# First expert's weight split in a fused attention, dense and expert kernel: from GpSimd in four chunks to ScalarE and VectorE in eight pieces

### Which function is being tuned?

```python
x = attention(q, k, v, proj)                 # bucketed softmax attention, 2 x 8 heads, 768 tokens
h = x @ w_in                                 # dense stage: 1536 x 512 @ 512 x 2048
x = (h * np.clip(h + 3.0, 0.0, 6.0) / 6.0) @ w_out          # 1536 x 2048 @ 2048 x 512
...                                          # router: noisy logits, two of 8 experts for each token
for e in range(E):                           # experts: w1[e] is 512 x 1024, w2[e] is 1024 x 512
    for k in range(2):
        mask = top2[:, k] == e
        h = np.maximum(x[mask] @ w1[e], 0.0)
        out[mask] += top2_w[mask, k, None] * (h @ w2[e])
```

### Which lines change?

The four GpSimd splits and their semaphores go. Expert 0 is treated like the others: eight pieces, loaded by SyncE in steps 2, 3, 4, 5, 14, 15, 16 and 17 of the dense stage; ScalarE makes the high part and VectorE the low part at the end of their instructions for steps 4, 5, 14, 15, 16, 17, 30 and 31. The numbers of the pieces of the other experts shift by eight.

```diff
+        FIRST_LOADS = {(0, 2): 0, (0, 3): 1, (0, 4): 2, (0, 5): 3, (0, 14): 4, (0, 15): 5, (1, 0): 6, (1, 1): 7}
+        FIRST_SPLITS = {(0, 4): 0, (0, 5): 1, (0, 14): 2, (0, 15): 3, (1, 0): 4, (1, 1): 5, (1, 14): 6, (1, 15): 7}
...
-            def load_chunk(n):
-                src, c = chunks[n]
-                if n >= 2:
-                    sp.wait_ge(first_ready, n - 1)
-                sp.dma_start(stage[n % 2].rearrange("p (c n) -> p c n", c=c), src).then_inc(stage_loaded[n % 2], 16)
-
             def load_piece(k):
-                e, i = 1 + k // PIECES, k % PIECES
+                e, i = divmod(k, PIECES)
+                if k >= 4:
+                    sp.wait_ge(piece_low, k - 3)
                 dst = piece[k % 4] if i < 4 else piece[k % 4].rearrange("p (c n) -> p c n", c=2)
                 sp.dma_start(dst, piece_of(e, i)).then_inc(piece_loaded[k % 4], 16)
...
-                if f is not None and f >= 2 and group == 0 and f < 6:
-                    if f == 2:
+                if (group, f) in FIRST_LOADS:
+                    if (group, f) == (0, 2):
                         sp.wait_ge(zero_filled, 16 * 2 * BODIES)
                         sp.wait_ge(x0_low, 2 * PAIRS)
                         sp.wait_ge(out_zeroed, 16 * 2 * BODIES)
-                    load_chunk(f - 2)
+                    load_piece(FIRST_LOADS[group, f])
...
-            def split_chunk(n):
-
-                base = weights_at(0, 2 * (n // 2)) + (n % 2) * (EW // 2)
-                high, low = experts[:, base:base + EW // 2], experts[:, base + EW:base + EW + EW // 2]
-                pool.wait_ge(stage_loaded[n % 2], 16 * (n // 2 + 1))
-                nc.gpsimd.tensor_scalar(high, stage[n % 2], 1.0, 0.0, ALU.mult, ALU.add).then_inc(chunk_high, 1)
-                pool.wait_ge(chunk_high, n + 1)
-                nc.gpsimd.tensor_tensor(low, stage[n % 2], high.bitcast(FP32), ALU.subtract) \
-                    .then_inc(first_ready, 1)
-
-            for n in range(4):
-                split_chunk(n)
...
+            def high_piece(k):
+
+                e, i = divmod(k, PIECES)
+                act.wait_ge(piece_loaded[k % 4], 16 * (k // 4 + 1))
+                at = piece_at(e, i, 0)
+                nc.scalar.copy(experts[:, at:at + EW // 4], piece[k % 4]).then_inc(piece_high, 1)
...
                     relu(n + 1, i + 1)
                     high_g(n + 1, i + 1)
+                if (group, f) in FIRST_SPLITS:
+                    high_piece(FIRST_SPLITS[group, f])
...
+            def low_piece(k):
+
+                e, i = divmod(k, PIECES)
+                dve.wait_ge(piece_high, k + 1)
+                high, low = (experts[:, piece_at(e, i, part):][:, 0:EW // 4] for part in range(2))
+                nc.vector.tensor_tensor(low, piece[k % 4], high.bitcast(FP32), ALU.subtract).then_inc(piece_low, 1)
...
                     copy_gate((group - 1) * GT + f - 2)
+                if (group, f) in FIRST_SPLITS:
+                    low_piece(FIRST_SPLITS[group, f])
...
-                    pe.wait_ge(*((first_ready, 2) if e == 0 else (piece_low, (e - 1) * PIECES + 4)))
+                    pe.wait_ge(piece_low, e * PIECES + 4)
...
-                pe.wait_ge(*((first_ready, 3 + f // 4) if e == 0 else (piece_low, (e - 1) * PIECES + 5 + f // 2)))
+                pe.wait_ge(piece_low, e * PIECES + 5 + f // 2)
```

More of the change, by code:

```diff
@@ L174, in build @@
             hT_h = sb("hT_h", [P, 2, CAP], FP32R, phase)
-        stage = [stage_all[:, i * EW // 2:(i + 1) * EW // 2] for i in range(2)]
         piece = [stage_all[:, i * EW // 4:(i + 1) * EW // 4] for i in range(4)]
@@ L274, in build @@
         high_scattered = sem("high_scattered")
-        stage_loaded = [sem(f"stage_loaded{i}") for i in range(2)]
-        chunk_high = sem("chunk_high")
-        first_ready = sem("first_ready")
         piece_loaded = [sem(f"piece_loaded{i}") for i in range(4)]
@@ L578, in moe1_step @@
                         sp.wait_ge(out_zeroed, 16 * 2 * BODIES)
-                    load_chunk(f - 2)
+                    load_piece(FIRST_LOADS[group, f])
             over_moe1(sp, moe1_step)
             sp.wait_ge(gate_copied, NT)
-            sp.wait_ge(first_ready, 4)
-            for k in range(4):
+            for k in range(PIECES, PIECES + 4):
                 load_piece(k)
@@ L591, in _ @@
                 if e >= 1:
-                    for k in range(PIECES * e, PIECES * e + 4):
-                        sp.wait_ge(piece_low, k - 3)
+                    for k in range(PIECES * (e + 1), PIECES * (e + 1) + 4):
                         load_piece(k)
@@ L597, in _ @@
                 load_rows(e + 1)
-                for k in range(PIECES * e + 4, PIECES * e + 8):
-                    sp.wait_ge(piece_low, k - 3)
+                for k in range(PIECES * (e + 1) + 4, PIECES * (e + 2)):
                     load_piece(k)
@@ L987, in relu_high @@
                 nc.scalar.activation(hidden(n)[0], banks[:, n % 2, 0:CAP], ACT.Relu).then_inc(h_high, 1)
[L989 to L994, removed]
             def y_copy(e):
@@ L1010, in _ @@
                 if e + 1 < NE:
-                    high_piece(n)
+                    high_piece(n + PIECES)
                 if f == ECH - 1 and e + 1 < NE:
@@ L1341, in _ @@
                         pe.wait_ge(h_low, EU - ECH + f + 1)
-                        pe.wait_ge(piece_low, (NE - 2) * PIECES + 5 + f // 2)
+                        pe.wait_ge(piece_low, (NE - 1) * PIECES + 5 + f // 2)
                     high, low = (experts[:, weights_at(NE - 1, 2 + part) + f * DM:][:, 0:DM] for part in range(2))
@@ L1652, in relu_low @@
                     .then_inc(h_low, 1)
[L1654 to L1659, removed]
             def y_copy(e):
@@ L1710, in _ @@
                 if e + 1 < NE:
-                    low_piece(n)
+                    low_piece(n + PIECES)
                 if f == ECH - 1 and e + 1 < NE:
```

### What does the profiler show before the change?

The page is one execution under the profiler, slowest core; times in us unless marked ns, Lnnn a source line. Parts: engine busy times, 40 slices in busy tenths (PEclk is TensorE's granted clock), DMA queues, the critical chain, the costliest instruction groups (busy, mean ns, idle before and its releaser), DMA issues.

```text
span 918.9 us, 13766 instructions
## 1 busy us (share of the span) xinstructions
PE 830.1 (90%) x4600; PEld 763.7 (83%) x4600; DVE 530.1 (58%) x1007; ACT 424.4 (46%) x814; POOL 321.3 (35%) x385
## 2 busy tenths in 40 slices
PE   1799999999988799999999991199999999999994
PEld 1699999999976688888888881199999999999982
DVE  1699999999957755445544445045454554545520
ACT  0588888978852344444443431034333343433310
POOL 6587788877535600000000002700422313223131
PEclk9999999999999999999999996599999999999997
DMA  5767798776255432223222303643754646546020
GB/s 158 184 190 209 197 261 219 211 207 168 93 176 178 142 91 92 92 91 91 92 92 89 95 11 138 243 151 112 222 156 157 197 144 214 160 149 194 27 79 27
DMA packets 60040, 133.34 MB, mean 145 GB/s; under 512 B 9400, under 2 KB 12728, under 8 KB 59984
## 3 DMA queue, kind: packets, MB, share of 16 engines
q1 hardware_dynamic: 52016, 114.20, 42.4%
q0 software_dynamic: 7680, 18.18, 6.0%
q10 hardware_dynamic: 288, 0.25, 0.1%
HBM read 80.87 MB, written 27.40 MB: 118 GB/s over the span
## 4 chain that ended last, share of the span: by engine, by line
PE 85%; DVE 5%; DMA 3%; POOL 2%; issue 2%; SPq 2%; ACT 1%; POOLq 0%; DVEq 0%
PE banks L1042 76%; PE banks L1079 7%; PE banks L1284 1%; PE banks L1271 1%; DMA wi_raw<-in_moe_w_in_dram 1%; DVE wo_l L1388 1%; SPq L428 1%; DVE wi_l L1388 1%; DMA xs<-x_sorted 1%; POOL x_sorted L790 1%; DVE g_l L1388 1%; PE banks L1198 0%; DMA k_lm<-bits 0%; POOL k_lm L642 0%; DMA x_sorted<-x_all,sl_lo 0%
## 5 line engine op out<-in xcount | busy, mean ns | idle before, releaser
L1042 PE MATMUL banks<-xT_h,experts 128*128 128x400 f32 x512 | 144.3, 346 | 1.2 <-DVE xT_l L1388 1.2
L1042 PE MATMUL banks<-hT_h,experts 128*128 128x400 f32 x448 | 120.1, 349 | 0.0
L807 POOL DMA_INDIRECT out_dram<-y_sb,put_at x32 | 41.3, 1290 | 199.6 <-DVE y_sb L1700 148.9
L1427 DVE TENSOR_SCALAR_CACHE_REDUCE probs<-banks 128x768 f32<-128x768 f32 x96 | 91.9, 957 | 24.2 <-PE banks L1042 20.8
L857 ACT ACTIVATE probs<-probs,neg_max 128x768 f32<-128x768 f32 x96 | 91.2, 950 | 28.9 <-DVE probs L1427 28.0
L790 POOL DMA_INDIRECT x_sorted<-x_all,sl_lo x12 | 12.0, 1003 | 257.1 <-DVE sl_hi L1628 253.8
L866 ACT CAST pT_h<-banks 128x384 fp32r<-128x384 f32 x192 | 83.0, 484 | 35.9 <-PE banks L1079 35.6
L1388 DVE SCALAR_TENSOR_TENSOR pT_l<-banks,pT_h 128x384 fp32r<-128x384 f32 x192 | 97.1, 547 | 4.2 <-ACT pT_h L866 3.7
L987 ACT ACTIVATE hT_h<-banks 128x400 fp32r<-128x400 f32 x56 | 28.3, 505 | 151.4 <-PE banks L1042 151.4
L1042 PEld LDWEIGHTS banks<-xT_h,experts 128*128 128x128 f32 x512 | 96.2, 190 | 1.6 <-DVE xT_l L1388 1.5
L1650 DVE SCALAR_TENSOR_TENSOR hT_l<-banks,hT_h 128x400 fp32r<-128x400 f32 x56 | 32.2, 574 | 105.2 <-ACT hT_h L987 105.2
(11 more groups left out here) (202 smaller groups left out, 1852.2 us busy)
## 6 DMA issues: line engine op xcount, KB each, us to landing
stage_all<-in_moe_w_dram SPq DMA_DIRECT2D x56, 512.0 KB, 3.8
wi_raw<-in_moe_w_in_dram SPq DMA_DIRECT2D x48, 256.0 KB, 2.9
wo_raw<-in_moe_w_out_dram SPq DMA_DIRECT2D x48, 256.0 KB, 2.7
x_sorted<-empty_row SPq DMA_DIRECT2D x7, 1548.0 KB, 6.7
xs<-x_sorted SPq DMA_DIRECT2D x16, 403.1 KB
k_hh<-k_pair_h SPq DMA_DIRECT2D x32, 192.0 KB
stage_all<-in_moe_w_dram SPq DMA_DIRECT2D x4, 1024.0 KB, 7.1
q_raw<-in_q_dram SPq DMA_DIRECT2D x8, 384.0 KB, 4.8
```

The costliest lines, as they stand in the source:

```text
L807: return nc.gpsimd.indirect_dma_start(out=out, out_offset=bass.IndirectOffsetOnAxis(ap=at, axis=0), in_=src, in_offset=None, bounds_check= ...
L1042: ins = mm(o, lhsT, rhs, start=first and n == 0, stop=last and n == len(pairs) - 1)
L1427: nc.vector.tensor_scalar(probs[i].rearrange("p (h n) -> p h n", h=2), banks[:, g % 2 * 2:g % 2 * 2 + 2, 0:HALF], MASKED, None, ALU.min, A ...
```

### How long did it take before?

| | before |
|---|---|
| time, median of 3 runs (us) | 919.57 (918.56 to 921.91) |
| the profiled execution (us) | 920.91, span 918.9 |
| busy PE / DVE / ACT / POOL (us) | 830.1 / 530.1 / 424.4 / 321.3 |
| L777 POOL, high part of a chunk, 128x2048, x4 | 2,022 ns each |
| L1492 DVE `g_f`, 128x512, x48 | 687 ns each |
| L904, L910, L922 ACT casts, 128x512, 250 to 340 us | 617, 618, 620 ns each |
| L916 ACT `g_f`, 128x512, 250 to 340 us | 688 ns each |
| load of a chunk, 1,024 KB, x4 (median from issue to landing) | 7.1 us |
| load of a piece, 512 KB, x56 | 3.8 us |
| load of `wi_raw` / `wo_raw`, 256 KB, x48 each | 2.9 / 2.7 us |

### What was predicted before the run?

TensorE sets the dense stage's pace, but VectorE, slowed by GpSimd's splits, makes it wait. 919.6 - 12.5 + 0.5 = 907.5 us, with 8 chances in 10 for 904 to 912 us.

### Did it help?

Run time went down by 1.1%.

| | before | after |
|---|---|---|
| time, median (us) | 919.07 (4 runs, 915.39 to 921.91) | 908.69 (4 runs, 907.74 to 910.65) |
| ratio | | 0.9889, 95% interval 0.9858 to 0.992 |
| span of the profiled execution (us) | 918.9 | 907.4 |
| busy PE / DVE / ACT / POOL (us) | 830.1 / 530.1 / 424.4 / 321.3 | 826.9 / 519.6 / 431.7 / 293.8 |
| dense matmuls end (us; start plus length in the chain of waits) | 547.59 | 534.92 |

The kernel became faster by 1.1%, some 10 us. VectorE was given eight more instructions and is busy 10.5 us less in all.

The account below looks back on a forecast made before the run.

Parts of the forecast that it names:

- The cause named in the prediction: Dense stage, 282 to 322 us: GpSimd's 4.8 us subtraction stretches VectorE's low parts from 0.69 to 1.39 us, with TensorE behind them.
- The sum: Dense stage: 9.0 us of PE idle and 3.4 us of lower clock removed, taken as 12.5 us, with 0.5 us added.
- The added work: Eight dense steps: a 1.22 us subtraction on VectorE and a ScalarE copy, at most twice 0.62 us, both fitting; 0.5 us for gaps.
- The rival by which the pieces delay `g_f`: Eight dense steps each lose about 2.4 us, both gains are eaten, 926 us; slower by over 0.5% was given 0.02.
- The step that was too simple: Dense stage: single VectorE instructions last 5.0 us, about one GpSimd subtraction, with TensorE behind; all 12.4 us lies on the path.

### Why was the prediction right, and which step of it was not?

**The main cause of the 10 us.** GpSimd's split instructions, which read SBUF, hold VectorE's low parts (the subtractions that make the low half of a weight tile) until they end. Before the change GpSimd worked through its four chunks in two runs of some 14 us (278.37 to 292.27 and 299.62 to 313.80 us), VectorE fell behind TensorE's pace, and TensorE stood idle for 9.0 us between 282 and 322 us, with 122 matmuls where 182 fit. Shown by putting it back: four splits of the old form that nobody uses, beside the changed kernel, took it from 908.7 to 921.5 us. As much GpSimd time in plain writes to SBUF left it at 908.7 us.

**The cause named in the prediction** (VectorE's low parts of 0.69 us stretched to 1.39 us on average by GpSimd's subtraction) was right. The Trainium skill says so as a rule: "SBUF — State Buffer", section Who interferes with whom, has a VectorE instruction with two SBUF inputs contend with a GpSimd instruction that reads SBUF, and not with one that only writes it. The traces agree in both halves: low parts of up to 5.1 us beside reading splits, 0.69 to 0.70 us beside 30 us of GpSimd writes; `g_f`, one input in PSUM, took 0.69 us beside a split.

**The sum** removed 12.5 us: 9.0 us in which TensorE was idle, and 3.4 us because its granted clock was 0.83 in two stretches of 10 us (1.00 is the upper of its two levels, 2.4 GHz; 0.50 the lower, 1.2 GHz). The dense stage ended 12.7 us earlier (534.92 against 547.59 us), which bears out the two terms together, not each by itself. Where 907.5 us was predicted, 908.69 us was measured. The profiled spans differ by only 11.5 us. Some 0.3 us went between the dense stage and the expert stage. The rest is a term that was missed, in the expert stage: its first 168 matmuls took 33.44 us after and 32.58 before, with a granted clock that rose later. The stretch that begins 7.7 us after the stage's first transpose, before:

```profile
600.00:610.00 10.00, 10.00 (x54) 9.99 (x54) 5.05 (x10) 4.32 (x6) 0.00 (x0) 0.95 0.49 134
```

and after:

```profile
587.64:597.64 10.00, 10.00 (x49) 9.98 (x49) 4.57 (x9) 4.06 (x6) 0.00 (x0) 0.86 0.45 122
```

0.09 of 10 us is 0.9 us. Whether every execution of the changed kernel pays it is open; there is one trace of each kernel. The sum also took its 12.5 us from one execution of the kernel before, of 920.91 us, which is 1.8 us above the median of 919.07 us; the profiled execution after is 0.5 us above its own. So 1.4 of the 11.8 us between these two executions are scatter from one execution to the next; the medians differ by 10.4 us.

**The added work**, eight pieces split by ScalarE and VectorE, was priced at 1.22 us on VectorE and at most 1.24 us on ScalarE per piece, within what a step of 24 matmuls has to spare, with 0.5 us for new gaps. It measured 1.22 and 1.04 us. From 270.62 us to the end of the dense stage TensorE shows no wait. The rival by which the pieces delay `g_f`, from which the operand of the next `down` is made (926 us), did not occur: the piece follows the step's last cast on ScalarE (`g_h`) and the step's last low part on VectorE (`g_l`).

**The step that was too simple** read TensorE's idle time as the direct price of single VectorE instructions of 5.0 us, about one GpSimd subtraction long. The holds alone cost little, some 1.2 us by the medians. With the same long GpSimd instructions, but the four splits started 16.7 us or more apart, the kernel took 909.9 us, with low parts of 5.1 us and TensorE idle for 0.06 us in the 10 us around one. With instructions of half the length, and the loads as close as before, it took 916.4 us. What counts is how long GpSimd goes on: runs of 6.6 to 6.9 us (spaced, long) and of 7.8 us (the change's eight loads, but GpSimd splits the pieces: 909.1 us) are absorbed, runs of 14 us and more are not. That the lead of two steps with which weights are loaded is what absorbs them fits this, but was not varied. So the change did two things: it moved the split to other engines, and it spread it over 28 steps. The spreading alone was enough, with the split still on GpSimd (909.1 and 909.9 us). Whether moving alone would have been enough is not shown, since no run moved the split without spreading it. The loads, the other suspect, are not the cause: two loads of 1 MB in a row without GpSimd's splits took 908.4 us. What one slow weight load (6.48 us) in the trace of before cost by itself is open.

### What carries over to other kernels?

Before a helper's work on GpSimd is moved or removed, look at its runs beside VectorE: here it was a long stretch of back-to-back instructions that read SBUF (14 us and more, with up to 7.8 us absorbed) that cost, not GpSimd's busy time and not its longest instruction. Spacing the work was then nearly as good as moving it (909.9 against 908.7 us), and needed only a change of where the loads are issued. To tell contention from a delayed load, add the suspected work with no user beside the fast kernel: here the time came back (921.5 us), so it was contention.

### What did the runs show of the hardware that was not expected?

- The hold goes both ways, one instruction at a time. In the kernel before with GpSimd's instructions cut in half, GpSimd's high part of 1,024 columns took 1.05 us when VectorE was free and 1.48 to 1.51 us when a held low part went first; the low part of 2.40 us took 2.70 us in the same way. Lines of GpSimd in that kernel's timeline:

```profile
280.39 1.05 POOL L780 TENSOR_SCALAR experts<-stage_all 128x1024 fp32r<-128x1024 f32 x1 [9.80 <-DMA stage_all<-in_moe_w_dram]
281.53 2.40 POOL L782 TENSOR_TENSOR experts<-stage_all,experts 128x1024 fp32r<-128x1024 f32 x1
283.90 1.49 POOL L780 TENSOR_SCALAR experts<-stage_all 128x1024 fp32r<-128x1024 f32 x1
285.48 2.71 POOL L782 TENSOR_TENSOR experts<-stage_all,experts 128x1024 fp32r<-128x1024 f32 x1
```

  So cutting GpSimd's instructions lengthened GpSimd's run, and VectorE passed one low part between two of them.
- A lost microsecond of TensorE need not show as a lower clock. With gaps of at most 1.12 us the granted clock stayed at 1.00 in every 10 us from 292 to 322 us of the kernel with halved instructions, while 34 matmuls were missing there (104 of 138, some 7.4 us). The kernel before had gaps of 3.26 and 2.92 us, and two stretches at 0.83. The unused splits made a gap of 4.57 us, and the stretch in which it falls was at 0.66. The length of a gap does not decide it alone: the unused splits also made one of 3.30 us, and from the second matmul behind it on they started some 0.23 us apart, at the upper level (2.4 GHz); behind the gap of 4.57 us they started 0.43 us apart, at the lower (1.2 GHz). The first three matmuls behind each gap:

```profile
292.61 0.47 PE L1032 MATMUL banks<-wo_h,g_h 128*128 128x512 f32 x1 [3.30 <-ACT g_h L908]
292.91 0.39 PE L1032 MATMUL banks<-wo_l,g_h 128*128 128x512 f32 x1
293.14 0.40 PE L1032 MATMUL banks<-wo_h,g_h 128*128 128x512 f32 x1
...
305.60 0.79 PE L1032 MATMUL banks<-x0T_h,wi_h 128*128 128x512 f32 x1 [4.57 <-DVE wi_l L1378]
306.19 0.63 PE L1032 MATMUL banks<-x0T_l,wi_h 128*128 128x512 f32 x1
306.62 0.63 PE L1032 MATMUL banks<-x0T_h,wi_l 128*128 128x512 f32 x1
```
